# A delta-rule layer ahead of two feed-forward layers: the outputs' state part in eight tiles by head parity over three PSUM banks, and a new order of three pieces of work in tile 0

**Profiler page.** The page is one execution under the profiler, slowest core; times in us unless marked ns, Lnnn a source line. Parts: engine busy times, 40 slices in busy tenths (PEclk is TensorE's granted clock), DMA queues, the critical chain, the costliest instruction groups (busy, mean ns, idle before and its releaser), DMA issues.

```text
span 990.6 us, 24405 instructions
## 1 busy us (share of the span) xinstructions
PE 965.5 (97%) x10288; PEld 787.4 (79%) x10288; DVE 602.2 (61%) x1480; ACT 405.9 (41%) x700; POOL 39.7 (4%) x54
## 2 busy tenths in 40 slices
PE   7799999999999999999999999999999999999998
PEld 6578788777877887787778888888888888888887
DVE  7789788787878697879646773433434334333332
ACT  5567344344334344343435553332333333333332
POOL 5710000000000000000000000000000000000000
PEclk9799999999999999999999999999999999999999
DMA  8432132013001301110003511001010010000000
GB/s 262 149 98 66 51 93 79 17 35 99 38 26 34 95 34 34 38 45 29 2 13 128 176 48 65 1 5 59 1 64 0 1 65 1 32 1 1 33 0 32
DMA packets 28844, 50.75 MB, mean 51 GB/s; under 512 B 2368, under 2 KB 17728, under 8 KB 28736
## 3 DMA queue, kind: packets, MB, share of 16 engines
q1 hardware_dynamic: 28736, 49.19, 15.4%
HBM read 39.75 MB, written 9.44 MB: 50 GB/s over the span
## 4 chain that ended last, share of the span: by engine, by line
PE 91%; DVE 2%; DMA 2%; ACT 2%; issue 2%; SPq 1%; DVEq 0%; ACTq 0%
PE psum L1290 39%; PE psum L1266 39%; PE psum L1033 2%; PE psum L1189 2%; PE psum L1118 2%; PE psum L1058 2%; PE psum L1164 1%; PE psum L1156 1%; PE psum L1151 1%; PE psum L989 1%; DMA ring<-in_v_s 1%; DVE act_g L1589 1%; DMA wo_st<-in_w_out 0%; PE psum L1004 0%; PE psum L1212 0%
## 5 line engine op out<-in xcount | busy, mean ns | idle before, releaser
L1266 PE MATMUL psum<-x_hi,w 128*128 128x512 f32 x1152 | 391.2, 394 | 1.1 <-DVE act_g L1589 1.1
L1290 PE MATMUL psum<-g_hi,w 128*128 128x512 f32 x1152 | 390.0, 394 | 0.0
L1266 PEld LDWEIGHTS psum<-x_hi,w 128*128 128x128 f32 x1152 | 216.8, 188 | 49.4 <-issue 1.5
L1290 PEld LDWEIGHTS psum<-g_hi,w 128*128 128x128 f32 x1152 | 216.2, 188 | 48.7 <-issue 2.0
L1595 DVE TENSOR_TENSOR g_lo<-act_g,g_hi 128x512 fp32r<-128x512 f32 x192 | 132.5, 690 | 176.2 <-ACT g_hi L868 176.0
L1266 PE MATMUL psum<-x_lo,w 128*128 128x512 f32 x576 | 224.4, 390 | 0.0
L1290 PE MATMUL psum<-g_lo,w 128*128 128x512 f32 x576 | 224.3, 389 | 0.0
L868 ACT ACTIVATE g_hi<-act_g 128x512 fp32r<-128x512 f32 x192 | 121.3, 632 | 244.8 <-PE psum L1290 190.3
L1589 DVE TENSOR_TENSOR act_g<-act_g 128x512 f32<-128x512 f32 x96 | 66.4, 692 | 112.9 <-ACT act_g L861 112.9
L1266 PEld LDWEIGHTS psum<-x_lo,w 128*128 128x128 f32 x576 | 108.5, 188 | 21.3
L1290 PEld LDWEIGHTS psum<-g_lo,w 128*128 128x128 f32 x576 | 108.2, 188 | 21.3
(11 more groups left out here) (141 smaller groups left out, 640.1 us busy)
## 6 DMA issues: line engine op xcount, KB each, us to landing
kt_sb<-in_k_t SPq DMA_DIRECT2D x24, 256.0 KB, 4.7
qt_sb<-in_q_t SPq DMA_DIRECT2D x23, 256.0 KB, 3.3
ring<-in_v_s SPq DMA_DIRECT2D x24, 192.0 KB, 3.1
between_layers<-y_out SPq DMA_DIRECT2D x6, 768.0 KB, 3.9
x_sb<-between_layers SPq DMA_DIRECT2D x6, 768.0 KB, 5.6
result<-y_out SPq DMA_DIRECT2D x5, 768.0 KB, 3.9
gram_or_states<-in_k_s SPq DMA_DIRECT2D x15, 192.0 KB, 2.4
wi_st<-in_w_in SPq DMA_DIRECT2D x7, 384.0 KB, 3.7
```

What stands on the lines that cost most here:

```text
L1266: ins = pe.matmul(h_ps[n % 2][:, :], w_in_part(layer, f // GW, part)[:, kt, fs], x[:, kt, :], start=(at == 0), stop=(at == len(terms) - 1))
L1290: ins = pe.matmul(acc[kt][:, :], w_out_part(layer, f // GW, part)[:, f % GW, ds], g[n % 2][:, :], start=(f == 0 and j == 0), stop=(f == NF ...
```

**Timings so far.**

| what | value |
|---|---|
| time, median of 3 | 992.59 us (989.08 to 994.44) |
| the profiled execution's own time, its span | 992.34 us, 990.6 us |
| mean granted TensorE clock over the span | 0.993 |
| busy: TensorE, VectorE, ScalarE, GpSimd | 965.5 (97%), 602.2 (61%), 405.9 (41%), 39.7 us (4%) |
| TensorE busy from 60 to 104 us; granted clock | 42.93 of 44 us; 1.00 |
| TensorE busy from 104 to 155 us; granted clock | 48.52 of 51 us; 0.97 |
| TensorE busy from 340 to 525 us; granted clock | 182.85 of 185 us; 1.00 |
| state change of chunk 0, items 0 to 3 | 56.72 to 58.72 us |
| outputs of the first item of chunk 3 | 323.50 to 325.05 us, 28 products of 128x32 tiles |

**Task.**

```python
# q, k, v: (4, 8, 768, 48); beta: (4, 8, 768); w_in: (384, 2048); w_out: (2048, 384)
def _attn_ref(q, k, v, beta):
    k_n = k / (np.linalg.norm(k, axis=-1, keepdims=True) + 1e-06)
    state = np.zeros((B, H, D, D), dtype=np.float32)
    for t in range(S):
        kt, vt, bt = (k_n[:, :, t], v[:, :, t], beta[:, :, t, None])
        y[:, :, t] = np.einsum('bhd,bhde->bhe', q[:, :, t], state)
        v_old = np.einsum('bhde,bhd->bhe', state, kt)
        state = state + bt[:, :, :, None] * np.einsum('bhd,bhe->bhde', kt, vt - v_old)
    return y

def _moe_ref(x, w_in, w_out):            # first layer
    h = x @ w_in
    g = np.where(h >= 1, h, np.where(h <= -1, 0.0, (h + 1) ** 2 / 4))
    return g @ w_out

def _moe2_ref(x, w_in, w_out):           # second layer
    r = np.maximum(x @ w_in, 0.0)
    return (r * r) @ w_out

def reference(**inputs):
    attn_out = _attn_ref(q, k, v, beta)
    x = attn_out.transpose(0, 2, 1, 3).reshape(B * S, H * D)      # (3072, 384)
    return _moe2_ref(_moe_ref(x, ...), ...)
```

**Modification.** It does four things. The main state part of the outputs, for chunks 2 to 5, goes as eight matmuls over the 48 rows of one head each (rows 0 to 47 for even heads, 64 to 111 for odd ones) in place of eight over all 128 rows; the two heads of a pair write to different banks, so an item lies in banks 5, 6 and 7 and one ScalarE instruction copies two items. Features are ordered by the heads' parity in all chunks. In tile 0 ScalarE copies the solution (`solved`) and takes the gain root, one step later than before, ahead of the weight split and the activation, and VectorE does the residual ahead of the mask. The state changes of chunk 0 are done two ahead of the first step and two in step 1, and ScalarE takes up the latter after step 2.

```diff
         def y_ps(m):
-            if m < B:
-                return bank[(4, 2, 3, 5)[m]]
-            return bank[((7, 5) if m < BY_BLOCK * B else (5, 6))[m % 2]]
+            if m < BY_BLOCK * B:
+                one_bank = bank[(4, 2, 3, 5)[m]] if m < B else bank[(7, 5)[m % 2]]
+                return one_bank[:, 0:DM].rearrange("p (k t) -> p k t", k=KT)
+            return psum[:, 5:8, m % 2 * P:(m % 2 + 1) * P]
...
         def root_at(t, f):
             n, at = inverse_at(t, f)
-            return n if at == 0 else None
+            return n if at == (0 if t else 1) else None
...
-            def x_out(m):
-                act.wait_ge(y_done, m + 1)
+            def x_out(m, items):
+                act.wait_ge(y_done, m + items)
                 act.wait_ge(x_lo_ready, x_parts(m // B))
-                act.activation(x1[:, :, m % B * P:(m % B + 1) * P], y_ps(m)[:, 0:DM].rearrange("p (k t) -> p k t", k=KT),
-                               ACT.Copy).then_inc(x_ready, 1)
+                at = y_ps(m) if items == 1 else psum[:, 5:8, 0:2 * P]
+                act.activation(x1[:, :, m % B * P:(m % B + items) * P], at, ACT.Copy).then_inc(x_ready, items)
...
             def beside(t, f):
                 m = outputs_at(t, f)
-                if m is not None:
-                    x_out(m)
-                    x_out(m + 1)
+                if m is not None and t:
+                    x_out(m, 2)
+                if m is not None and not t:
+                    x_out(m, 1)
+                    x_out(m + 1, 1)
                 n, hp = diagonal_at(t, f)
                 if n is not None:
                     gd_out(n, hp)
                 n = root_at(t, f)
-                if n is not None:
+                if n is not None and t:
                     gain_root(n)
...
                 if f == 1 and t:
                     drain(0, t - 1)
+                k = solve_at(t, f)
+                if k is not None and not t:
+                    for b in range(B):
+                        solved(k, b)
+                if root_at(t, f) is not None and not t:
+                    gain_root(root_at(t, f))
                 if split_at(n):
                     split_weights(*split_at(n))
                 if changed_at(t, f) is not None:
                     solved_rows(changed_at(t, f))
                 square_part(n)
-                k = solve_at(t, f)
-                if k is not None and not t:
-                    for b in range(B):
-                        solved(k, b)
...
             first_states(0)
-            first_states(2)
             for n in range(STEPS):
                 first_step(n)
+                if n == 2:
+                    first_states(2)
...
                 elif b > 1:
-                    pe.wait_ge(x_ready, m - 1 - B)
-                elif b == 1 and c >= BY_BLOCK:
+                    pe.wait_ge(x_ready, m - b % 2 - B if c >= BY_BLOCK else m - 1 - B)
+                elif c >= BY_BLOCK:
                     pe.wait_ge(running_ready, 2 * changes_to(c, blocks_of(c)))
                 states = state_of(c, 0)
+                by_parity = c >= BY_BLOCK
...
                 def dst(j, kt):
-                    return y_ps(m)[j * MAIN:(j + 1) * MAIN, kt * P:(kt + 1) * P]
-
-                for kt in range(2):
-                    if c:
-                        for j in range(HP):
-                            jj = kt * HP + j
-                            at = 0 if jj % 2 == 0 else D + REST
-                            pe.matmul(dst(j, kt), states[:, b * HP + jj // 2, :, :].rearrange("p h e -> p (h e)")[:, at:at + MAIN],
-                                      queries(jj // 2), start=True, stop=False)
-                    for j in range(HP):
-                        jj = kt * HP + j
-                        at = 0 if jj % 2 == 0 else HW + REST
-                        pe.matmul(dst(j, kt), u_sb[:, b * HP + jj // 2, at:at + MAIN], kq_of(m, jj % 2)[:, jj // 2, :],
-                                  start=(c == 0), stop=True)
+                    return y_ps(m)[j * MAIN:(j + 1) * MAIN, kt, :]
+
+                def pair(a):
+                    return states[:, b * HP + a, :, :].rearrange("p h e -> p (h e)")
+
+                if by_parity:
+                    for a in range(HP):
+                        for hp in range(2):
+                            rows = slice(hp * DP, hp * DP + D)
+                            pe.matmul(dst(a, hp), states[rows, b * HP + a, hp, hp * REST:hp * REST + MAIN], queries(a)[rows, :],
+                                      start=True, stop=False)
+                for hp in range(2):
+                    if c and not by_parity:
+                        for a in range(HP):
+                            pe.matmul(dst(a, hp), pair(a)[:, hp * (D + REST):hp * (D + REST) + MAIN], queries(a), start=True, stop=False)
+                    for a in range(HP):
+                        at = hp * (HW + REST)
+                        pe.matmul(dst(a, hp), u_sb[:, b * HP + a, at:at + MAIN], kq_of(m, hp)[:, a, :], start=(c == 0), stop=True)
...
-            for m in range(B):
+            for m in range(2):
                 state_change(m)
...
                 first_product(n)
+                if n == 1:
+                    for m in range(2, B):
+                        state_change(m)
                 beside(t, f)
...
                 ahead(t, f, False)
                 activated(n)
+                k = residual_at(t, f)
+                if k is not None and not t:
+                    residual(k)
                 m = products_at(t, f)
                 if m is not None and (residual_at(t, f) is None or not t):
                     masked(m)
                 ahead(t, f, True)
                 if f == NF - 1 and t + 1 < NTT:
                     x_low(0, t + 1)
-                k = residual_at(t, f)
-                if k is not None:
+                if k is not None and t:
                     residual(k)
...
-    order = [j * D + e for j in range(H) for e in range(MAIN)]
+    order = [j * D + e for hp in range(2) for j in range(hp, H, 2) for e in range(MAIN)]
```

More of the change, by code:

```diff
@@ L452, in squares @@
             return diag[:, :, :].rearrange("p r j -> p (r j)")[:, 0:FLAT:STEP]
-        def x_new(m):
-            return y_ps(m)[:, 0:DM].rearrange("p (k t) -> p k t", k=KT)
         def item_times(m):
@@ L756, in x_high_first @@
                 act.wait_ge(y_done, m + 1)
-                act.activation(x_hi0[:, :, item_times(m)], x_new(m), ACT.Copy).then_inc(x_hi_ready, 1)
+                act.activation(x_hi0[:, :, item_times(m)], y_ps(m), ACT.Copy).then_inc(x_hi_ready, 1)
             def gram_out(m):
@@ L1143, in dst @@
                 def dst(j, kt):
-                    return y_ps(m)[j * MAIN:(j + 1) * MAIN, kt * P:(kt + 1) * P]
-                for kt in range(2):
-                    if c:
-                        for j in range(HP):
-                            jj = kt * HP + j
-                            at = 0 if jj % 2 == 0 else D + REST
-                            pe.matmul(dst(j, kt), states[:, b * HP + jj // 2, :, :].rearrange("p h e -> p (h e)")[:, at:at + MAIN],
-                                      queries(jj // 2), start=True, stop=False)
-                    for j in range(HP):
-                        jj = kt * HP + j
-                        at = 0 if jj % 2 == 0 else HW + REST
-                        pe.matmul(dst(j, kt), u_sb[:, b * HP + jj // 2, at:at + MAIN], kq_of(m, jj % 2)[:, jj // 2, :],
-                                  start=(c == 0), stop=True)
+                    return y_ps(m)[j * MAIN:(j + 1) * MAIN, kt, :]
[14 more added lines that the diff above has]
+                        pe.matmul(dst(a, hp), u_sb[:, b * HP + a, at:at + MAIN], kq_of(m, hp)[:, a, :], start=(c == 0), stop=True)
                 if c:
                     for a in range(HP):
-                        pe.matmul(dst(a, 2), states[:, b * HP + a, :, :].rearrange("p h e -> p (h e)")[:, MAIN:2 * MAIN],
-                                  queries(a), start=True, stop=False)
+                        pe.matmul(dst(a, 2), pair(a)[:, MAIN:2 * MAIN], queries(a), start=True, stop=False)
                 for hp in range(2):
@@ L1576, in x_low_first @@
                 dve.wait_ge(x_hi_ready, m + 1)
-                dve.tensor_tensor(x_lo0[:, :, item_times(m)], x_new(m), x_hi0[:, :, item_times(m)].bitcast(F32), ALU.subtract
+                dve.tensor_tensor(x_lo0[:, :, item_times(m)], y_ps(m), x_hi0[:, :, item_times(m)].bitcast(F32), ALU.subtract
                                   ).then_inc(x_lo_ready, 1)
```

**Forecast.** The prediction took TensorE, busy 97% of the span, to bound the kernel. It summed 1.0 (start of tile 0), 3.7 (step 10) and 1.1 (outputs) to 5.8 us, 0.6%, so 987.0 us, range 983.5 to 991.0.

**After the run.** Change in run time: -0.23%.

The changed kernel takes 990.53 us (median of 20) against 992.85 us for the kernel before (median of 20). The ratio is 0.9977, with a 95% interval of 0.9967 to 0.9987: 2.3 us faster, between 1.3 and 3.3. The forecast was 5.8 us. The time lies just inside the range that was given, but the gain is less than half of what was summed up. One of the 20 executions of the changed kernel took 1913.28 us and is left out of the ratio. The profiled execution took 990.27 us, with a span of 988.6 us and a mean granted clock of 0.993.

A forecast was written before the change was run, and what follows sets the result against it.

The forecast's parts named there:

- The start of tile 0: Tile 0, before the third W_in product: two state changes move into TensorE's 1.07 us idle, worth 1.0 us.
- The copies of the solution in step 10: Tile 0, step 10: copying first removes TensorE's 2.2 us wait and the lowered clock behind it, 1.5 us; together 3.7 us.
- The slack of what was put back: Tile 0, step 10: the delayed activation was said to have more than a step of slack.
- The outputs: Chunks 2 to 5: a pair saves 0.44 us by eight-tile waves, less 0.30 for three switches; 1.1 us over eight pairs.
- The wait for the running states: Outputs, first item: it now also waits for states ready 0.17 us before it starts; no cost, or one or two tenths.
- The strongest way to no gain: Outputs' half-height tiles don't run side by side, +2.4 us, and held-back activations open an equally long new stall; then 993.5 us.

**Why the gain was less than half of the forecast.**

The mechanism of the gain in tile 0 was right; one term of the sum was mis-sized (the outputs) and two losses were missed. The main cause of the small gain is that in the profiled executions 4.4 us were won in tile 0 and 2.4 us given back later: 1.1 us to a wait that the new order itself made, 1.2 us to a late load of instructions and 0.2 us to a longer wait for keys, while the eight-tile outputs, forecast at 1.1 us, brought nothing. With all three parts for tile 0 put back and the outputs' change kept the kernel was 1.8 us slower than before (0.2 to 3.3), so the whole gain comes from them.

- **The start of tile 0: forecast 1.0 us, measured 0.97.** Two state changes moved from ahead of the first step into the idle before the third first product. That product waited 1.07 us before and doesn't wait now.
- **The copies of the solution in step 10: forecast 3.7 us, measured 3.5.** The wait of 2.19 us for ScalarE is gone. The granted clock was 0.84 from 104 to 115 us, behind that idle, and is 1.00 now. Between the substitution of step 9 and the solve of step 11 the lead grows from 0.85 to 4.38 us. ScalarE's root, held by VectorE's transpose until 105.7 us, had kept the copies back, and copying first was the right cure.
- **The slack of what was put back: missed.** The forecast looked at the activation of step 10, which now stands behind the copies, and found more than a step of slack. It didn't follow the other thing behind the copies, the split of the weights, into the later steps. In step 13 the split is of the group that the very next step needs. ScalarE had been free for 3.80 us and then did 2.00 us of copies before the 0.85 us split; VectorE's low part ended at 131.34 us, and TensorE's product started at 131.44, after 0.82 us of idle. With the split alone put ahead of the copies in that step the idle was gone, the work behind it came 1.1 us earlier, and the kernel took 3.5 us less than before (2.0 to 5.1); its profiled execution also lacked the stall of the late load below. The new order cures step 10 and hurts step 13.
- **The outputs: forecast 1.1 us, measured 0.** The forecast set one wave saved an item (0.44 us a pair of items) against three changes of the tile's row height, at 0.10 us each. The saved wave was sized rightly: with the eight-tile part done twice the second pass cost 0.22 us, so the eight tiles run side by side. The failed step is the price of the changes: it was read from a substitution that goes from 128 rows to 64, the way back was taken to be the same, and it is 0.15 to 0.16. A pair saves 0.44 us and pays 2 x 0.16 + 0.11 = 0.43. Measured, a pair takes 3.21 us with eight tiles, 3.20 with four put back and 3.19 in the kernel before. With the eight-tile parts of a pair's two items put side by side, and so one way back less, it takes 3.05. "TensorEngine Tiling (Array Packing)" in the Trainium skill, section Tiling Modes, says that going to another tiling mode, as opposed to another tile, drains TensorE. This trace agrees in so far as each change costs time: 0.11 us on the way in from 128x32 to 64-row tiles and 0.16 on the way out.
- **The late instruction load: not foreseen.** TensorE stalled for 1.43 us inside the outputs of chunk 2, where the kernel before stalled for 0.28. With the outputs' change alone the stall was 1.70 us and the kernel 1.8 us slower than before (0.2 to 3.3); with four tiles put back it was still 1.38. So it belongs neither to the eight tiles nor to tile 0. What the changed kernels with a stall have in common is that a 16 KB load of TensorE's instructions starts 0.8 to 1.3 us after the start of the second item's outputs; in the two kernels without a stall it starts 3.4 and 3.6 us ahead of it, just before the bulk loads of keys are issued. Why it starts late stays open; that it stands behind the bulk loads is likely but not shown. The size is from one execution of each kernel and two of the changed one (1.43 and 1.85 us).
- **The wait for the running states: as forecast.** The first item of a chunk now waits for the states too, forecast at nothing or one or two tenths. No such wait shows; the first item's outputs of chunk 3 start 0.33 us after the last matmul before them in both kernels.
- **The strongest way to no gain** named tiles that don't run side by side (they do) and a new stall behind the held-back activations as long as the old one. A stall came, of 0.8 us and in another step, but behind the weight split and not the activation. Two sums don't come out as written: 992.59 less 5.8 is 986.8 and not 987.0, and 2.4 us more for the outputs with 1.0 less for the start would make 994.0 for this case, where it gave 993.5.

The sum by the traces: 0.97 + 3.5 - 0.1 (small losses up to step 9) - 1.1 - 0.2 (a longer wait for the keys' load `kn_sb` in step 15) - 1.2 + 0 is about 2, against 2.3 us (1.3 to 3.3) timed.

**What to carry to other kernels.**

When work is pulled to the front of an in-order engine, follow every item that now stands behind it, in every step in which the new order holds, and look up who needs it next: an order that cures one step can starve another. Packing matmuls into more tiles paid here only where the packed ones stood together: price both changes of shape, in and out, from rows, against the waves saved. And judge changes of one or two per mille by the spacing of the same work in two traces, since the start-up alone differed by up to 5.2 us between executions; where a stall varies from execution to execution, one trace of each kernel is not enough.

**What the runs showed of the hardware.**

- Eight fp32 matmul tiles of 48 rows by 32 columns take 0.22 us for 128 columns, as four tiles of 128 rows by 32 columns do. Leaving them for 128-row tiles costs 0.16 us, entering them 0.11.
- TensorE's instructions come in loads of 16 KB while it runs, 82 of them in this kernel and 84 with 512 instructions more. Near 229 us one that starts late stalls it in mid-group, under the releaser "issue", at the same instruction in each kernel. Its size was 0.28 us in the kernel before and 1.38 to 1.85 in five other executions. In these six the load started 2.9 to 4.3 us after the bulk loads of keys began to be issued; in the two executions without a stall it started 0.05 and 0.06 us ahead of them.
- An idle of 1.85 us was followed by a lowered clock in one execution, the one with one change of row height less (0.81 from 229 to 238 us, and 1.5 us more of time behind the stall), and not in the repeated run of the kernel after, where the same 1.85 us left it at 1.00. So, as an estimate from these figures, such a stall can cost nearly twice what its row shows.
- The stage before the first outputs, the same code in all eight executions, ended anywhere from 50.83 to 56.05 us.
